# Attention with two MLP layers, chunk 0: even heads' value products with 128 columns in two parts, and a new order of the last pair's output and of the query rounding

### Which function is being tuned?

```python
def _attn_ref(q, k, v):                      # (2, 8, 576, 64)
    q_rot, k_rot = (rotate(q), rotate(k))    # rotary embedding
    scores = scale * np.matmul(q_rot, k_rot.transpose(0, 1, 3, 2))
    scores = scores - np.max(scores, axis=-1, keepdims=True)
    attn = np.exp(scores)
    attn = attn / (np.sum(attn, axis=-1, keepdims=True) + 1e-09)
    return np.matmul(attn, v)

x = attn_out.transpose(0, 2, 1, 3).reshape(B * S, H * D)      # (1152, 512)
x = silu(x @ w_in) @ w_out                                    # 512 -> 2048 -> 512
x = elu(x @ w2_in) @ w2_out                                   # 512 -> 2048 -> 512
```

### Which lines change?

Heads 0, 2 and 4 of chunk 0 take their products as `value_products`, with 128 columns, in two parts: key tiles 0 and 1 in the odd head's last tile, tiles 2 to 4 in the next head's first. Their output is copied by ScalarE from the other half of the rows, and VectorE adds the own half (`add_outputs`). The odd heads 1, 3 and 5 stay direct. The division of a pair (`scale_outputs`) is one tile later and stands between a maximum and a residue; the rounding of the pair's output (`output_hi`) and its residue (`output_lo`) stand in the next even head's first tile, behind its exponential. The rounding of queries stands in the odd head's last tile. The odd heads' products wait for the addition where they waited for the copy.

```diff
+        def direct(i):
+            return i < DIRECT and i % 2 == 1
         def added(i):
-            return i + 1 - DIRECT
+            return sum(not direct(h) for h in range(i + 1))
...
# ScalarE
-                if i < DIRECT:
-                    nc.scalar.copy(dst, pv_out[lower, :]).then_inc(out_lo_copied, 1)
-                elif i // H == 1:
+                if i // H == 1:
                     nc.scalar.copy(halves(dst), pv_parts(others, HI)).then_inc(out_lo_copied, 1)
...
                 exp_tile(n)
+                if t == 0 and i in (4, 6):
+                    output_hi(p - 2)
                 if t == 1 and i in range(2, DIRECT + 1, 2):
                     copy_out_lo(i - 2)
...
                 if i % 2 == 0:
-                    if t == 0:
-                        queries_hi(p + 1)
+                    if n == 0:
+                        queries_hi(1)
...
-                elif p:
-                    if t == 0:
+                else:
+                    if t == 0 and p:
                         widen_sums(p - 1)
                     if t == 2 and i < H - 1:
-                        output_hi(p - 1)
+                        queries_hi(p + 2)
...
# VectorE
-                if p < 3:
-                    dve.wait_ge(out_lo_copied, 2 * p + 2)
-                else:
-                    dve.wait_ge(out_added, added(2 * p + 1))
+                dve.wait_ge(out_lo_copied, 2 * p + 2)
+                dve.wait_ge(out_added, added(2 * p + 1))
...
                 if t == 1 and i in range(3, DIRECT + 2, 2):
                     copy_out(i - 2)
+                if t == 1 and i in range(2, DIRECT + 1, 2):
+                    add_outputs(i - 2)
+                if t == 2 and i in (3, 5):
+                    scale_outputs(p - 1)
                 if n:
                     probs_lo(n - 1)
                 if t == 0 and i:
                     end_lo(i - 1)
-                if i % 2 == 0:
-                    if t == 1 and p:
-                        invert_sums(p - 1)
-                else:
-                    if t == 1 and p:
-                        scale_outputs(p - 1)
-                    if t == 2 and p and i < H - 1:
-                        output_lo(p - 1)
+                if t == 0 and i in (4, 6):
+                    output_lo(p - 2)
+                if t == 1 and i % 2 == 0 and p:
+                    invert_sums(p - 1)
+                if t == 1 and i == H - 1:
+                    scale_outputs(p - 1)
...
# TensorE, direct_products
-                    if i % 2:
-                        pe.wait_ge(out_lo_copied, i)
-                    elif i:
-                        pe.wait_ge(out_scaled, i // 2)
+                    pe.wait_ge(out_added, added(i - 1))
...
-            def value_products(i):
+            def value_products(i, tiles=range(VT)):
...
-                    for m in range(4):
-                        for part in (LO, HI):
-                            nc.tensor.matmul(pv_out, v_st[:, own, m, :], pt[part][buf][:, m, :],
-                                             start=m == 0 and part == LO, stop=False)
-                    last = nc.tensor.matmul(pv_out, v_st[:, own, 4, :], pt_end[buf], start=False, stop=True)
-                last.then_inc(pv_done, 1)
+                    for m in tiles:
+                        if m == 4:
+                            last = nc.tensor.matmul(pv_out, v_st[:, own, 4, :], pt_end[buf], start=False, stop=True)
+                        else:
+                            for part in (LO, HI):
+                                nc.tensor.matmul(pv_out, v_st[:, own, m, :], pt[part][buf][:, m, :],
+                                                 start=m == 0 and part == LO, stop=False)
+                if tiles[-1] == VT - 1:
+                    last.then_inc(pv_done, 1)
...
                 if i % 2 == 0 and i:
                     if t == 0:
-                        direct_products(i - 2, range(3, VT))
+                        value_products(i - 2, range(2, VT))
                     if t == 1:
                         direct_products(i - 1, range(2))
                     if t == 2:
                         direct_products(i - 1, range(2, VT))
                 if t == 2 and i % 2:
-                    if i < DIRECT:
-                        direct_products(i - 1, range(3))
-                    else:
-                        value_products(i - 1)
+                    value_products(i - 1, range(2) if i < H - 1 else range(VT))
```

More of the change, by code:

```diff
@@ L1155, in direct_products @@
                                              start=m == 0 and probs == LO, stop=False)
-            def value_products(i):
+            def value_products(i, tiles=range(VT)):
                 c, h, buf = i // H, i % H, buffer_of(i)
[L1159 to L1164, removed]
-                else:
-                    pe.wait_ge(out_scaled, i // 2)
+                if tiles[0] == 0:
+                    pe.wait_ge(pt_lo_done, QN * i + QN)
+                    if c < 2:
+                        pe.wait_ge(v_lo_done, i // 2 + 1)
+                    if i % 2 or i > H:
+                        pe.wait_ge(out_added, added(i - 1))
+                    elif i:
+                        pe.wait_ge(out_scaled, i // 2)
+                if tiles[-1] == VT - 1:
+                    pe.wait_ge(end_lo_done, end_count(i))
                 own, other = (H * (c > 0) + h) % SLOTS, h % SLOTS
```

### Where does the old version spend its time?

The page is one execution under the profiler, slowest core; times in us unless marked ns, Lnnn a source line. Parts: engine busy times, 40 slices in busy tenths (PEclk is TensorE's granted clock), DMA queues, the critical chain, the costliest instruction groups (busy, mean ns, idle before and its releaser), DMA issues.

```text
span 546.8 us, 9534 instructions
## 1 busy us (share of the span) xinstructions
PE 536.3 (98%) x3259; PEld 525.9 (96%) x3259; DVE 290.9 (53%) x603; ACT 380.2 (70%) x829; POOL 344.9 (63%) x277
## 2 busy tenths in 40 slices
PE   8799999999999999999999999999999999999997
PEld 7688899999999999999999999999999999999997
DVE  5788865743368953436663348784334530067400
ACT  3889889966678967768886668886666653356531
POOL 5988889859737646646555654455455566566662
PEclk9999999999999999999999999999999999999999
DMA  8677754676355446343434333333344344334440
GB/s 318 183 234 200 191 169 149 184 202 187 119 169 177 124 144 191 117 133 129 132 121 126 119 114 107 114 122 109 111 128 131 116 135 132 119 121 131 134 145 29
DMA packets 45790, 79.52 MB, mean 145 GB/s; under 512 B 6832, under 2 KB 14384, under 8 KB 45744
## 3 DMA queue, kind: packets, MB, share of 16 engines
q1 hardware_dynamic: 44016, 76.57, 46.1%
q10 hardware_dynamic: 1728, 2.36, 1.2%
HBM read 63.57 MB, written 2.36 MB: 121 GB/s over the span
## 4 chain that ended last, share of the span: by engine, by line
PE 92%; ACT 3%; DMA 2%; SPq 1%; POOL 1%; issue 1%; ACTq 0%; POOLq 0%
PE banks L1218 73%; PE banks L1111 5%; PE banks L1088 3%; PE banks L1094 3%; PE banks L1179 3%; PE banks L1172 2%; DMA k_raw<-k 1%; ACT prob L574 1%; PE banks L1154 1%; ACT pt L594 1%; PE banks L1132 1%; POOL k_raw L400 0%; DMA k_st<-k_raw 0%; ACT v_st L563 0%; PE banks L1181 0%
## 5 line engine op out<-in xcount | busy, mean ns | idle before, releaser
L450 POOL TENSOR_TENSOR w_lo<-w_raw,w_hi 128x512 fp32r<-128x512 f32 x192 | 247.1, 1292 | 182.3 <-ACT w_hi L651 182.2
L651 ACT CAST w_hi<-w_raw 128x512 fp32r<-128x512 f32 x189 | 116.9, 622 | 31.7 <-PE banks L1218 29.4
L1218 PE MATMUL banks<-x_lo,w_hi 128*128 128x384 f32 x384 | 128.9, 336 | 0.1
L1218 PE MATMUL banks<-g_lo,w_hi 128*128 128x384 f32 x384 | 128.5, 335 | 0.0
L1218 PE MATMUL banks<-x_hi,w_lo 128*128 128x384 f32 x384 | 128.5, 335 | 0.0
L1218 PE MATMUL banks<-g_hi,w_lo 128*128 128x384 f32 x384 | 128.5, 335 | 0.0
L1218 PE MATMUL banks<-x_hi,w_hi 128*128 128x384 f32 x384 | 128.4, 334 | 0.0
L1218 PE MATMUL banks<-g_hi,w_hi 128*128 128x384 f32 x384 | 128.4, 334 | 0.0
L798 DVE TENSOR_REDUCE neg_max<-banks 128x1 f32<-128x576 f32 x72 | 54.2, 754 | 52.7 <-PE banks L1094 51.2
L1218 PEld LDWEIGHTS banks<-x_lo,w_hi 128*128 128x128 f32 x384 | 72.1, 188 | 1.2 <-issue 0.8
L663 ACT ACTIVATE act_buf<-banks 128x384 f32<-128x384 f32 x96 | 47.3, 493 | 37.0 <-PE banks L1218 36.5
(11 more groups left out here) (119 smaller groups left out, 729.2 us busy)
## 6 DMA issues: line engine op xcount, KB each, us to landing
w_raw<-w SPq DMA_DIRECT2D x192, 256.0 KB, 2.7
q_raw<-q SPq DMA_DIRECT2D x11, 384.0 KB, 3.8
q_one<-q_raw SPq DMA_DIRECT2D x44, 96.0 KB, 2.8
k_raw<-k SPq DMA_DIRECT2D x7, 576.0 KB, 5.6
k_st<-k_raw SPq DMA_DIRECT2D x28, 144.0 KB, 2.9
v_raw<-v SPq DMA_DIRECT2D x8, 320.0 KB, 3.4
out<-act_buf ACTq DMA_DIRECT2D x12, 192.0 KB, 2.3
k_both<-k_st SPq DMA_DIRECT2D x15, 144.0 KB, 2.9
```

The lines of the kernel that those rows point to most:

```text
L450: nc.gpsimd.tensor_tensor(w_st[LO][:, slot, :], w_raw[:, slot, :], w_st[HI][:, slot, :].bitcast(F32), ALU.subtract).then_inc(w_lo_done, 1)
L651: nc.scalar.copy(w_st[HI][:, slot, :], w_raw[:, slot, :]).then_inc(w_hi_done, 1)
L1218: last = nc.tensor.matmul(dst, w_st[wp][:, slot, m * P:(m + 1) * P], src[xp][:, tile, :], start=start and n == 0, stop=stop and n == 2)
```

### How long did it take before?

| | |
|---|---|
| median of 3 runs | 548.87 us (548.54 to 549.07) |
| profiled execution | 548.6 us, span 546.8 us |
| TensorE matmuls busy | 536.3 us (98%) |
| ScalarE busy | 380.2 us (70%) |
| VectorE busy | 290.9 us (53%) |
| GpSimd busy | 344.9 us (63%) |
| granted TensorE clock | 1.0 in all 40 slices |
| chain that ended last | TensorE 92%, ScalarE 3%, DMA 2% |

### Faster or slower?

The kernel needs nearly the same time, 0.16% less.

| | before | changed |
|---|---|---|
| median | 548.89 us (548.5 to 549.66, 22 runs) | 547.91 us (547.32 to 548.93, 22 runs) |
| ratio | | 0.9984, 95% interval 0.9979 to 0.999 |
| profiled execution, span | 548.6 us, 546.8 us | 547.72 us, 545.9 us |
| TensorE matmuls | 3259 | 3244 |

By the medians the kernel is 0.98 us faster, 0.18%; the ratio, which is not that of the two medians, says 0.16%. The prediction said 547.7 us, so the time lies well inside its range. As a class it is "within 0.2%", which had a chance of 0.33, and not the likelier "faster by over 0.2%".

What follows compares the result with a forecast made beforehand. No engine alone was taken to bound the kernel around the change; of three bounds on the gain VectorE's was smallest, 3 periods by 0.44 us, 1.3 us, of which 1.2 us was taken: 547.7 us, range 546.6 to 549.2.

Steps and rivals of the forecast that it cites:

- Which matmuls leave the chain, and how much: Odd head's last tile: nine even-head matmuls become four, 0.87 us less each for heads 0, 2 and 4, 2.6 us in all.
- ScalarE's two gaps: ScalarE can follow only as far as it idles: 0.41 us before the copy, 0.50 us before the rounding, 0.91 us a period.
- VectorE has 0.44 us left a pair and is the smallest bound: VectorE, idle about 1.0 us in 12.91, gets a 0.56 us addition; the 0.44 us left is the smallest of three bounds.
- The sum: VectorE's room a pair: 9.22 us busy in 10, about 1.0 us idle in 12.91, less 0.56 us for the addition.
- the estimate of 1.3 us: The gain in chunk 0 if VectorE bounds it: 3 periods by 0.44 us, of which 1.2 us was taken.
- The rival: VectorE's 1.14 us residue delays the addition odd-head products need; each period grows 0.3 us, 549.8 us; slower had chance 0.18.
- The same gain for each pair: Each of the three periods of head pairs was to gain the same 0.44 us.
- What is saved is passed on: Savings before 62 us reach the kernel's time, since TensorE hardly waits in the MLP behind; 1.2 us was taken.

### Why was the prediction right, and which of its steps were not?

The main cause: the five matmuls that leave each of three pairs of heads stood on the chain of waits, and the new order lets ScalarE follow. From one spreading of the sums to the next, the three pairs of heads of chunk 0 ran 0.71, 0.18 and 0.26 us shorter, 1.15 us in the two traces; the medians are 0.98 us apart (548.89 and 547.91 us). More was gained up to the transposes ahead of the next pair's first scores (0.71, 0.61 and 0.85 us), and keys that landed late took 0.43 and 0.58 us of it back in the later two pairs.

Neither half of the change does it alone. With the products changed and the old order kept, the kernel took 548.48 us (ratio to before 1.0001, interval 0.999 to 1.0012). With the new order and the old products it took 549.21 us (1.0007, 0.9998 to 1.0015). In their traces the three pairs together took 38.37 and 39.04 us, against 38.88 us before and 37.73 us with both. So the parts add up to 0.35 us (0.51 gained, 0.16 lost), and together they bring 1.15 us. Each of these sums is of one execution. Which of the moves in the new order (the division, the output's rounding and residue, the rounding of queries) is needed was not tried one by one.

Point by point:

- **Which matmuls leave the chain, and how much: right.** The nine products of the even head (1.56 us) in the odd head's last tile became four (0.79 us in the same pair, 0.70 us in the pair before it). 0.87 us a pair was forecast, 0.77 and 0.86 us were measured (from 1.56 and 1.57 us).
- **ScalarE's two gaps, ahead of the output's rounding and ahead of the copy of an even head's output, are where it can be taken: right.** Before, ScalarE waited 0.50 us for the division ahead of the output's rounding and 0.41 us for the products ahead of the copy. They are linked. With the new order alone the first was gone and the second grew to 1.11 us. With the products alone the second was gone and the first stayed (0.51 and 0.72 us). Only both together leave 0.21 us for a maximum and 0.31 us for the copy.
- **VectorE has 0.44 us left a pair and is the smallest bound: wrong step.** The sum took 0.56 us for the new addition and left VectorE's other work as it was. The addition took 0.54 us, but the residue of the pair's output, in its new place, took 0.58 and 0.56 us where it had taken 1.14 and 1.27 us. So in the whole second pair VectorE was 11.75 us busy, after 11.74. With the addition cut to 8 of 384 columns the kernel took 548.01 us, as much as the changed kernel. VectorE's addition wasn't the bound that the estimate of 1.3 us rested on. What bounded the later pairs in the trace, the landing of the keys, had no term in the sum. That the forecast, 547.7 us, came near the 547.91 us is therefore partly luck.
- **The rival, that the odd head's products wait for the addition: seen, but without its price.** TensorE does wait, 0.50 and 0.47 us, at the odd head's first product. In the kernel before its weight loads had idled 0.49 us for an exponential one tile later, and that wait is gone; the pairs became shorter, not 0.3 us longer.
- **The same gain for each pair: wrong.** The first pair gained 0.71 us and the others 0.18 and 0.26 us. The first has no earlier pair's output to divide and to round, and VectorE was only 10.29 us busy in its 13.02 us before. In the later two TensorE idles 0.19 and 0.35 us for keys to be placed, which it had not done in those pairs before: the new pair's scores start 0.84 and 1.01 us behind the transposes ahead of them, where 0.41 and 0.43 us were enough before. That is 0.43 and 0.58 us of late keys. Without it the gains would be 0.61 and 0.85 us, an estimate from these rows that takes nothing else to have moved.
- **What is saved is passed on: right.** The MLP's first product came 0.93 us sooner, and the span was 0.9 us shorter.

What the late keys come from is seen in part. In the changed kernel's chain, from 42.76 to 59.2 us, GpSimd's row of work ends with the residue of the queries, then the transfers of queries and keys are issued one behind the other, and the last one lands 2.43 us after its issue. In the kernel before, the keys of the third pair, issued at 57.87 us, landed after 2.4 us, some 0.2 us ahead of the scores at 60.43 us: there was hardly any room (in the pair before it 0.8 us). The keys of the second pair, issued at 42.89 us in the changed kernel, took 3.7 us to land, after 2.5 us before. In single executions the landing of such a placement took 2.4 to 4.6 us from its issue. With GpSimd relieved of 1.3 us a pair, the keys of the first pair took 4.1 us and the kernel 548.7 us. With GpSimd and ScalarE both relieved, each pair reached its last transposes 0.39, 0.58 and 0.37 us sooner than in the changed kernel, but keys took 4.3, 4.3 and 4.6 us to land, the scores came 1.51, 1.40 and 1.67 us behind the transposes, and the kernel took 548.33 us. So where the scores of a new pair came late in these traces, it was for the keys.

What is open: why the landing varies, how much time keys placed earlier would give (no such kernel was tried), and what holds the pairs whose keys are in time: with GpSimd alone relieved the third pair had them in time and still took 12.76 us, after 12.69 us in the changed kernel. VectorE is a part of it: with ScalarE relieved of about 0.7 us a pair, VectorE's residue of the pair's output took 1.34 us, TensorE waited 1.26 us for the addition behind it, and the kernel took 548.43 us. ScalarE, VectorE and GpSimd each have about 12 us of work for a pair, and a relief of one shifts the others' operations against each other and against the transfers. That this balance is a limit of its own is argued from these runs and not shown by one of them.

In the changed kernel the scores of head 4 start at 33.95 us with keys issued at 30.81 us, 3.14 us later; before it was 34.58 and 31.22 us, 3.36 us. The slack against a late landing is smaller than it was.

### What carries over to other kernels?

Where two short waits of one engine stand a few operations apart, ask whether closing one merely opens the other: here the new order alone took away 0.5 us of waiting at one place and added 0.7 us at the next, and it paid only once the matmuls ahead of the second were fewer. An engine's room, reckoned from its busy time, is only good if its operations keep their durations; look first for one whose duration in the trace is about double that of its twin elsewhere (1.14 against 0.54 us), since moving it can pay for an operation that is added. For each transfer on which a pair depends, note how long before its use it lands: one that lands 0.2 us ahead of its use is not seen in the chain of waits, and it can take back part of what is removed ahead of it. Here 0.43 and 0.58 us of 0.61 and 0.85 us went that way, and relieving single engines behind or beside it brought nothing.

### What did the runs show of the hardware?

The same residue, 128 x 384 from two operands in SBUF, takes VectorE very different times. In the kernel before it started at 37.44 us, while GpSimd was in a multiplication, and took 1.14 us; ahead of the last pair's output, at 65.87 us, with GpSimd idle, it took 0.54 us. GpSimd's operation at that time, from the same trace:

```profile
35.49 2.68 POOL L400 TENSOR_TENSOR k_raw<-k_raw,k_table 128x1152 f32<-128x1152 f32 x1
...
38.25 1.62 POOL L405 TENSOR_TENSOR k_raw<-k_raw 128x576 f32<-128x576 f32 x1
```

The multiplication ended at 38.17 us and the residue at 38.58 us, and GpSimd's next operation took 1.62 us where it otherwise took 1.42 to 1.44 us. In the changed kernel the residue started 0.18 us before a GpSimd operation ended and took 0.58 us, and then GpSimd's rounding residue of the queries took 1.32 us instead of 1.01. These are the rows of GpSimd:

```profile
37.60 1.44 POOL L409 TENSOR_TENSOR k_raw<-k_raw 128x576 f32<-128x576 f32 x1
...
39.00 1.32 POOL L436 TENSOR_TENSOR q_raw<-q_raw 128x384 fp32r<-128x384 f32 x1
```

The two cases follow one pattern: the residue ended 0.41 us after the GpSimd operation that it met in the first (38.17 and 38.58 us), and 0.40 us after it in the second (39.04 and 39.44 us), though that operation had 0.73 us still to run in the one and 0.18 us in the other. Between 30 and 75 us, in the seven traces in which the residue met a GpSimd operation and overlapped it by over 0.13 us, 12 residues in all, it ended 0.40 to 0.42 us after that operation, and took 0.58 to 1.34 us. One that overlapped by 0.10 us took 0.56 us, and those that met none took 0.54 to 0.56 us. The GpSimd operation behind it ended 1.29 us (1.42 to 1.44 us when undisturbed) or 0.86 to 0.88 us (1.01 to 1.02 us) after the residue, and a rounding of weights that took 0.61 us by itself ended 0.46 to 0.48 us after it. So the two engines hold each other up, and the place in the order decides how long and which of them pays. By these rows about 0.13 us of the residue's 0.54 us can pass while the other operation still runs; that is an estimate, 0.54 less 0.41 us.

The Trainium skill, on the page "SBUF — State Buffer", section "SBUF: two separate sides", says that VectorE and GpSimd share one pair of SBUF ports as an exclusive lock, for VectorE's operations with two SBUF inputs among others, against a GpSimd operation that reads SBUF, and that the one that starts first keeps it for the whole instruction. The traces agree: those 12 residues ended 0.40 to 0.42 us after the GpSimd operation that was under way, however long that one had still to run, and the GpSimd operation behind it ended the later for it (1.32 us instead of 1.01 us, 1.62 us instead of 1.43 us).
